# Fifty-six more matmuls on the identity between the opening stages of TensorE's program

## The diff under test

`stay_warm(count, bank)` issues `count` matmuls of the 128x128 identity with itself into a PSUM bank. It is now also called eight times between the stages of the opening, with 4, 4, 8, 8, 8, 8, 8 and 8 matmuls, each time into a bank that is then not in use.

```diff
             stay_warm(WARM_UP, hid34)
             transposed(0)
+            stay_warm(4, y7)
             pe.wait_ge(s_pow, 4)
             for a in range(PAIRS):
                 mm = pe.transpose(acc2[:, P * a:P * a + P], pow_k[:, a, :], ident)
             mm.then_inc(s_powT, 1)
+            stay_warm(4, y7)
             pe.wait_ge(s_zero, 2)
             score(0)
             transposed(1)
+            stay_warm(8, y7)
             score(1)
             transposed(2)
+            stay_warm(8, y7)
             transposed(3)
+            stay_warm(8, y7)
             attend(0)
             score(2)
             pe.wait_ge(s_tab, 1)
+            stay_warm(8, acc2)
             attend(1)
             score(3)
+            stay_warm(8, hid34)
             attend(2)
+            stay_warm(8, hid34)
             attend(3)
             key_value(KV_FIRST[0])
             key_value(KV_FIRST[1])
```

## The computation

```python
# r, k, v: (4, 8, 768, 48); w, u: (8, 48)
for t in range(S):
    cur = np.einsum('bhd,bhe->bhde', u[None] * kt, vt)
    y[:, :, t] = np.einsum('bhd,bhde->bhe', rt, state + cur)
    state = w[None, :, :, None] * state + np.einsum('bhd,bhe->bhde', kt, vt)
x = y.transpose(0, 2, 1, 3).reshape(3072, 384)
h = x @ w_in                       # 384 -> 2048
x = (np.maximum(h, 0.0) ** 2) @ w_out   # 2048 -> 384
h = x @ w_in2                      # second layer, own weights
out = (h - np.tanh(h)) @ w_out2
```

## Where the time went without the edit

| | before |
|---|---|
| median of 3 runs | 901.22 us |
| the profiled execution | 901.57 us, span 899.8 us |
| TensorE busy | 871.5 us, 97% of the span |
| VectorE busy | 595.0 us, 66% |
| ScalarE busy | 452.7 us, 50% |
| GpSimd busy | 489.5 us, 54% |
| mean granted clock of TensorE | 0.991 |
| share of TensorE in the chain that ended last | 88% |

### One profiled run, no edit

The page is one execution under the profiler, slowest core; times in us unless marked ns, Lnnn a source line. Parts: engine busy times, 40 slices in busy tenths (PEclk is TensorE's granted clock), DMA queues, the critical chain, the costliest instruction groups (busy, mean ns, idle before and its releaser), DMA issues.

```text
span 899.8 us, 17121 instructions
## 1 busy us (share of the span) xinstructions
PE 871.5 (97%) x6936; PEld 719.9 (80%) x6936; DVE 595.0 (66%) x814; ACT 452.7 (50%) x858; POOL 489.5 (54%) x374
## 2 busy tenths in 40 slices
PE   7696999999999999999999999999999999999998
PEld 6475888888888888888888878888888888888886
DVE  6756755664654666444356578787787787787775
ACT  5334323223322222231133677777777777777775
POOL 7624544453544445242346776666666666666664
PEclk9997999999999999999999999999999999999999
DMA  6721211311120131111023000000000000000100
GB/s 231 274 93 58 77 39 59 115 58 55 61 89 27 59 115 58 53 63 67 40 68 108 1 1 1 36 1 0 36 1 1 35 1 1 36 1 0 37 1 35
DMA packets 11598, 47.16 MB, mean 52 GB/s; under 512 B 1408, under 2 KB 1536, under 8 KB 11520
## 3 DMA queue, kind: packets, MB, share of 16 engines
q1 hardware_dynamic: 11520, 46.08, 14.4%
HBM read 41.36 MB, written 4.72 MB: 51 GB/s over the span
## 4 chain that ended last, share of the span: by engine, by line
PE 88%; DVE 5%; ACT 3%; POOL 2%; issue 1%; DMA 1%; SPq 0%; ACTq 0%; DVEq 0%; POOLq 0%
PE acc L601 14%; PE acc L602 13%; PE acc L603 13%; PE hid L601 10%; PE hid L603 10%; PE hid L602 10%; PE sc L603 3%; PE sc L601 3%; PE sc L602 3%; PE sc L635 2%; PE y L664 2%; PE y L650 1%; DMA x2T<-in_nat 1%; ACT area L436 1%; DVE area L845 1%
## 5 line engine op out<-in xcount | busy, mean ns | idle before, releaser
L363 POOL TENSOR_TENSOR g_l<-g_f,g_h 128x512 fp32r<-128x512 f32 x96 | 129.9, 1354 | 192.8 <-ACT g_h L450 192.8
L601 PE MATMUL acc<-g_h,wout_h 128*128 128x512 f32 x564 | 223.8, 397 | 0.6 <-POOL g_l L382 0.6
L602 PE MATMUL acc<-g_l,wout_h 128*128 128x512 f32 x564 | 221.1, 392 | 0.0
L603 PE MATMUL acc<-g_h,wout_l 128*128 128x512 f32 x564 | 220.8, 391 | 0.0
L450 ACT ACTIVATE g_h<-g_f 128x512 fp32r<-128x512 f32 x96 | 60.5, 631 | 281.5 <-DVE g_f L882 280.9
L377 POOL TENSOR_TENSOR area<-area 128x512 f32<-128x512 f32 x96 | 125.8, 1311 | 103.7 <-ACT area L468 103.7
L601 PE MATMUL hid<-x_h,win_h 128*128 128x512 f32 x432 | 168.6, 390 | 0.5 <-DVE x_l L872 0.5
L602 PE MATMUL hid<-x_l,win_h 128*128 128x512 f32 x432 | 168.3, 390 | 0.0
L603 PE MATMUL hid<-x_h,win_l 128*128 128x512 f32 x432 | 168.2, 389 | 0.0
L382 POOL TENSOR_TENSOR g_l<-g_f,g_h 128x512 fp32r<-128x512 f32 x96 | 128.6, 1339 | 32.9 <-ACT g_h L483 32.9
L601 PEld LDWEIGHTS acc<-g_h,wout_h 128*128 128x128 f32 x564 | 106.5, 189 | 25.0 <-POOL g_l L382 1.5
(11 more groups left out here) (131 smaller groups left out, 1147.9 us busy)
## 6 DMA issues: line engine op xcount, KB each, us to landing
x2T<-in_nat SPq DMA_DIRECT2D x13, 736.0 KB, 6.4
area<-in_nat SPq DMA_DIRECT2D x11, 736.0 KB, 5.0
x2T<-in_tt SPq DMA_DIRECT2D x10, 512.0 KB, 3.8
area<-in_tt SPq DMA_DIRECT2D x10, 512.0 KB, 3.6
out<-x2T SPq DMA_DIRECT2D x18, 256.0 KB, 2.2
x2T<-in_win SPq DMA_DIRECT2D x4, 768.0 KB, 6.3
x2T<-in_wout SPq DMA_DIRECT2D x4, 768.0 KB, 7.9
area<-in_win SPq DMA_DIRECT2D x4, 768.0 KB, 4.3
```

What stands on the lines that cost most here:

```text
L363: pool.tensor_tensor(g_l[:, m % 4, :], g_f[:, m % 2, :], g_h[:, m % 4, :].bitcast(F32), ALU.subtract).then_inc(s_gl1, 1)
L601: pe.matmul(dst, wh, xh, start=first, stop=False)
L602: pe.matmul(dst, wh, xl, start=False, stop=False)
L603: return pe.matmul(dst, wl, xh, start=False, stop=last)
```

## On the chip

Change in run time: +0.73%.

The changed kernel takes 907.98 us, median of 6 runs (905.95 to 909.28), against 901.03 us for 6 runs of the kernel before on the same chip: ratio 1.0073, 95% interval 1.0061 to 1.0084, or +7.0 us.

The account below looks back on a forecast made before the run. TensorE bounds from about 82 us, before that a chain of waits alternating between TensorE, VectorE and ScalarE; 1.8 + 10.6 - 7.2 = +5.2 us, less 0.4 for slack, gave 906.0 us, range 903.6 to 907.8.

Parts of the forecast that it names:

- the two groups of four: Ahead of transposed(1): about 1.7 and 0.9 us of cost, 0.8 given back by faster transposes and score(0), so +1.8 us.
- the six groups of eight: Between the opening's later stages: 1.76 us each, 10.6 together, less 6.4 for waits and perhaps 0.8 for overlapped starts.
- A cost by the count of matmuls: Rival in the follow-ups: added activity makes TensorE's clock fall longer, costing 7 us per 56 matmuls; no chance given.
- The 0.4 us taken off for slack behind the opening: Behind attend(3), from x_high to act1: small waits may absorb 0.4 us, nearly all the rest arrives at the end.
- The clock: Opening: already high by 10.55 us; falls to 0.50 in 42 to 46 us after a 5.6 us idle stretch left unchanged.

## Review

### Why the prediction was right, and what it sized too small

The prediction said: slower, 906.0 us in a range of 903.6 to 907.8, because matmuls that produce nothing are paid in TensorE's in-order program wherever they are longer than the wait they fill, and because TensorE's clock was already high where they stand. The measured 907.98 us lies 2.0 above the point and 0.2 above the range (the ratio of 1.0073 on the first median of 901.22 us gives 907.8, its edge). So direction and mechanism came true and the size was forecast too small: +4.8 us against +7.0. In the traces three terms account for 1.9 of the missing 2.2 us, all with an error to the same side: 0.45 in the two groups of four, 1.0 in the six groups of eight and 0.4 in the slack behind them.

**The main cause of the slowdown** is displaced work in the opening: from the first transpose to the first hidden step the kernel took 29.59 us against 22.95, and 6.6 of the 7.0 us are there. The eight added groups take 14.0 us of TensorE, which runs its program in order, and filled waits, overlap and the earlier full pace of the first scores gave back only 7.4. It was shown from three sides. With the six groups of eight cut to 4, 2, 4, 4, 4 and 8, so that each only fills the wait that stood there, and the fours left out, the kernel took 901.33 us against 901.56: 26 extra matmuls at no cost. With the eights made sixteens, the stretch from the second tile's transposes to the first hidden step grew by another 10.7 us, the full length of the 48 further matmuls, since no wait was left to fill; in the whole time 7.8 of it were measured. With 52 such matmuls at two places where TensorE idled for 5.6 and 7.6 us anyway, the kernel was 1.6 us faster than before (899.93 us). A cost by the count of matmuls, which was the rival, gave 904.3 us for the first and 907.5 for the last of these.

**The two groups of four**, added ahead of the second tile's transposes, were put at +1.8 us. With these alone the opening grew by 1.8 us, with the whole change by 2.25 up to the second tile's transposes. The difference is the moment at which TensorE's pace doubled. The prediction counted on the four transposes of the powers of the decay, between the two groups, at the fast pace; in the profiled execution of the change they still took 0.85 us, as before, and with the fours alone 0.55. The mechanism was right: the groups stand before the second tile's transposes, which VectorE waits for, and with them alone no later wait of the opening shrank.

**The six groups of eight** were put at 10.6 us, less 7.2 for waits and overlap. The three behind a tile's transposes take 1.79 us each, the three behind scores or an attend 1.98: 11.3 in all. 6.9 us of this went into waits (6.4) and overlap (0.5). So the cost was put 0.7 us too low and what the waits take 0.3 too high: +4.4 us instead of +3.4. With the eights alone the kernel took 906.34 us, +4.8.

**The 0.4 us taken off for slack behind the opening** was wrong. The delay at the last attend, +6.29 us, arrived whole at 83 us, behind both idle stretches: key_value of tile 5 began 6.35 us later than before. Behind it the profiled execution lost 0.8 us in one pause of TensorE at 102 us, and two more feed-forward matmuls ran at half pace (0.43 us from start to start instead of 0.23), 0.4 us. Such a pause doesn't need the change: of two traces of the kernel before, one has a pause of 0.66 us at 221 us, and one has none.

**The clock** was judged rightly. It was at 2.4 GHz in the opening from about 10 us on: the two records of a matmul among a tile's transposes took 0.43 us at 6 us and 0.22 us at 10.5, with nothing added. It fell to 1.2 GHz only in the idle stretches of 5.6 and 7.6 us, and what stood behind them ran at that pace; the change left both as they were, 5.6 and 7.5 us long. The Trainium skill says in "TensorE: Matmul & The Clock Gate", section "What's actually happening": "the default state is throttled, and activity releases the throttle." This case's traces agree: in that of the kernel before TensorE is at half pace at 6 us, at full pace from about 10 us, and at half pace again (granted clock 0.50) behind the idle stretches. With the two stretches filled, the scores behind the first took 0.94 us instead of 1.45 and no matmul behind the second ran at half pace, against 8 before.

What stays open is a tail of up to 3 us outside the opening. With the fours alone the kernel took 3.9 us more, 2.1 beyond the 1.8 of its opening; with the eights made sixteens it took 7.8 us more than the change, where its opening says 10.7. So the costs of the parts, 3.9 and 4.8 us, don't add up to the 7.0 of the whole. One part of the tail is the count of matmuls at half pace: behind the two idle stretches the kernel before has 4 and 8 in both of its traces, the fours alone 7 and 11, the eights alone 2 and 5. It also shows outside the traces: the mean granted clock was 0.990 to 0.992 in the 23 runs of the kernel before and 0.988 to 0.991 in the 8 with the fours alone. By an estimate from their means, 0.9910 and 0.9898, over 900 us, that is 2.2 us more at half pace and at most 1.1 us lost. How a shift of the opening sets these counts was seen but not isolated.

### What to carry to other kernels

Before adding work that only keeps TensorE's clock up, look for the stretches in which the granted clock falls, and put it into the idle time just ahead of them, no longer than the wait there: here 52 matmuls so placed gave 1.6 us, though one of the two groups ended about 0.5 us too late, and 56 placed elsewhere cost 7. A wait of TensorE inside a chain that alternates between engines absorbs filler only up to its own length, 0.5 to 1.9 us here, and anything beyond it moves all that follows. And what a filler saves on TensorE is kept only where TensorE bounds: behind the first idle stretch it went into a wait for VectorE, which grew from 0.55 to 1.78 us. Last, a trace is one execution: read the place of a cost from it, and the size from the medians of many runs.

### What the runs showed of the hardware that was not expected

- The pace of TensorE at the start is not told by the granted clock of the profile. That column reads 1.00 from 5 to 10 us in the kernels before and after, while the two records of a matmul among the transposes took 0.43 us, twice their later 0.22. In the profiled execution with the groups cut to the length of the waits they took 0.22 us from the first one, at 6.08 us, with the same program of TensorE up to there. From the first transpose to those of the second tile this execution took 3.30 us, against 4.49 before.
- The clock also fell where TensorE had not idled long: with the two idle stretches filled, it fell behind a wait of 1.78 us (granted clock 0.67 in 54 to 58 us), and 8 matmuls ran at half pace from 55.45 us. In 50 to 54 us TensorE had been busy for 2.37 of 4 us. No run separates the wait from that lower activity as the cause.
- A pause of TensorE of 0.5 to 0.8 us that the profile puts down to nothing ("issue") stands in five of the eight traces behind the opening (six pauses in all), at 57 and 271 us with the fours alone, at 102 after the change, at 172 with the idle stretches filled, at 221 before and at 257 with the eights alone. It hits other places in other executions, and it is as large as differences that one might want to read from a single span.
